# A two-layer network behind banded attention: the second down product of the last two tiles as seven half-block products

### What does this kernel compute?

```python
def _moe_ref(x, w_in, w_out, s, b):          # first layer, d_ff = 2048
    h = x @ w_in
    r = np.maximum(h, 0.0)
    return ((s * (r * r) + b) @ w_out).astype(np.float32)

def _moe2_ref(x, w_in, w_out, alpha):        # second layer, d_ff = 2048
    h = x @ w_in
    g = np.maximum(h, 0.0) + alpha * np.minimum(h, 0.0)
    return (g @ w_out).astype(np.float32)

x = attn_out.transpose(0, 2, 1, 3).reshape(B * S, H * D)
out = _moe2_ref(_moe_ref(x, ...), ...)
```

### Which lines change?

- The down product of tiles 2 and 3 is made of seven products of half blocks for each pair of hidden blocks. Each product has three units of 128 rows, and each unit three matmuls with 256 moving columns. Four products of a pair (`live`) run behind the pair's up product. Three (`deferred`) run after the tile's last pair: their token factors are kept in SBUF, and they add onto the banks of the live ones after those were copied out (`keep_total`). `join` adds the copies and banks up to the output.
- The weight factors of these seven products are made once, in tile 1 (`down_step`, `down_high`, `keep_plain`, `keep_sums`), kept in DRAM, and loaded back in tiles 2 and 3 through a ring of 14 buffers of 256 KB (`load_down`). The ring and the late token factors lie where `w_out` lay.
- The token factors: `pair_sum` makes four sums for each pair, and `live_high`, `live_low`, `late_high` and `late_low` split them, where `quarter_high` and `quarter_low` split the four quarters before.
- The lower branch of the activation moves from VectorE to ScalarE, as two instructions (`below`), except in the first pair of tile 1 and the first pair of tile 2.
- The order of work on each engine follows from this.

The core of the diff:

```diff
+    HALF = DM // 2
+    LIVE, LATE, RING = 4, 3, 14
+    NV = NW - 2
+    K_V = 2 * PER
+    TURNS = (LIVE + LATE) * PER
+    EVENTS = LIVE * PER + LATE * PER // 2
...
+    TILE_ORDER = [(i, c) for c in range(PER - 2) for i in range(LIVE)]
+    TILE_ORDER += [(0, PER - 2), (1, PER - 2), (2, PER - 2), (0, PER - 1), (3, PER - 2)]
+    TILE_ORDER += [(i, PER - 1) for i in range(1, LIVE)]
+    TILE_ORDER += [(4, c) for c in range(PER)] + [(5, 0), (5, 1)] + [(6, c) for c in range(PER)]
+    TILE_ORDER += [(5, c) for c in range(2, PER)]
+    AT = {entry: n for n, entry in enumerate(TILE_ORDER)}
...
+    def by_act(k):
+        return k not in (PER, K_V)
+    STEPS = 8 * PER
+    FIRST_STEPS, NEXT_STEPS = 5, 4
+    def steps(k, group):
+        if not PER < k < K_V:
+            return range(0)
+        at = (FIRST_STEPS + NEXT_STEPS) * (k - PER - 1)
+        cut = (at, at + FIRST_STEPS, at + FIRST_STEPS + NEXT_STEPS)
+        if k == K_V - 1:
+            cut = (at, at + FIRST_STEPS + 1, STEPS)
+        return range(cut[group], cut[group + 1])
...
+            def keep_plain(m, j):
+                r, h = ((0, 0), (1, 0), (1, 1))[j]
+                f = 2 * m + r
+                sp.wait_ge(*split_count(NP + f))
+                sp.dma_start(down_factors[m, (0, 3, 5)[j]].rearrange("p (w n) -> p w n", w=2),
+                             w_out[:, :, f, HALF * h:HALF * (h + 1)].bitcast(F32)).then_inc(plain_kept[j], 16)
+            def keep_sums(k, group):
+                for step in steps(k, group):
+                    if step % 8 in (2, 4, 5, 7):
+                        keep_sum(step // 8, (2, 4, 5, 7).index(step % 8))
+            def keep_sum(m, j):
+                sp.wait_ge(down_made, 8 * m + (3, 5, 6, 8)[j])
+                sp.dma_start(down_factors[m, (2, 6, 4, 1)[j]], down_part[j]).then_inc(sums_kept[j], 16)
+            def load_down(q):
+                v, at = divmod(q, TURNS)
+                i, c = TILE_ORDER[at]
+                if q >= RING:
+                    sp.wait_ge(f_used, q - RING + 1)
+                else:
+                    for j in range(3):
+                        sp.wait_ge(plain_kept[j], 16 * PER)
+                    if q < 12:
+                        sp.wait_ge(pair_down, K_V - 2)
+                    else:
+                        sp.wait_ge(rows_done, 2 * NOB)
+                if v == 0:
+                    for j in range(4):
+                        sp.wait_ge(sums_kept[j], 16 * (c + 1))
+                sp.dma_start(w_ring[q % RING].bitcast(F32), down_factors[c, i]).then_inc(w_here[q % RING], 16)
+            def next_down(q):
+                if q + RING < TURNS * NV:
+                    load_down(q + RING)
...
+            def live(k, i):
+                v, c = divmod(k - K_V, PER)
+                q = live_turn(k, i)
+                pe.wait_ge(f_ready, event(q))
+                pe.wait_ge(w_here[q % RING], 16 * (q // RING + 1))
+                if c == 0:
+                    if v == 0:
+                        pe.wait_ge(rows_act, 2 * NOB)
+                    elif i == 0:
+                        pe.wait_ge(joined, 7 * v - 2)
+                    elif i == 2:
+                        pe.wait_ge(joined, 7 * v)
+                for u in range(3):
+                    for m, (gi, wi) in enumerate(((0, 0), (0, 1), (1, 0))):
+                        mm = pe.matmul(unit(i, u), parts[q % 8][:, gi, u * 128:(u + 1) * 128],
+                                       w_ring[q % RING][:, HALF * wi:HALF * (wi + 1)],
+                                       start=(c == 0 and opens(i, u) and m == 0), stop=(c == PER - 1 and m == 2),
+                                       skip_group_check=True)
+                mm.then_inc(f_used, 1)
+            def deferred(v, d, c):
+                q = turn(v, LIVE + d, c)
+                pe.wait_ge(f_ready, event(q))
+                pe.wait_ge(w_here[q % RING], 16 * (q // RING + 1))
+                if c == 0:
+                    pe.wait_ge(total_kept, 8 * v + 2 * d + 2)
+                    if d == 1:
+                        pe.wait_ge(joined, 7 * v + 1)
+                for u in range(3):
+                    for m, (gi, wi) in enumerate(((0, 0), (0, 1), (1, 0))):
+                        mm = pe.matmul(unit((0, 2, 0)[d], u), parts[q % 8][:, gi, u * 128:(u + 1) * 128],
+                                       w_ring[q % RING][:, HALF * wi:HALF * (wi + 1)],
+                                       start=False, stop=(c == PER - 1 and m == 2), skip_group_check=True)
+                mm.then_inc(f_used, 1)
...
-            for k in range(1, NK):
+            for k in range(1, K_V + 1):
                 multiply(k, 0)
                 multiply(k, 1)
                 for n in range(NOB):
                     gathers(k - 1, n)
                     if n + 2 < 7:
                         multiply(k, n + 2)
-            for n in range(NOB):
-                gather(NK - 1, n)
+            for k in range(K_V + 1, NK):
+                tile, c = divmod(k - K_V, PER)
+                if c == 0:
+                    multiply(k, 0)
+                    multiply(k, 1)
+                    deferred(tile - 1, 1, 2)
+                    deferred(tile - 1, 1, 3)
+                    multiply(k, 2)
+                    multiply(k, 3)
+                    deferred(tile - 1, 1, 4)
+                    deferred(tile - 1, 1, 5)
+                    multiply(k, 4)
+                    deferred(tile - 1, 1, 6)
+                    multiply(k, 5)
+                    multiply(k, 6)
+                    deferred(tile - 1, 1, 7)
+                else:
+                    multiply(k, 0)
+                    multiply(k, 1)
+                    live(k - 1, 0)
+                    multiply(k, 2)
+                    multiply(k, 3)
+                    live(k - 1, 1)
+                    multiply(k, 4)
+                    live(k - 1, 2)
+                    multiply(k, 5)
+                    multiply(k, 6)
+                    if c == PER - 1:
+                        live(k, 0)
+                    live(k - 1, 3)
+                if c == PER - 1:
+                    for i in range(1, LIVE):
+                        live(k, i)
+                    for n in range(PER):
+                        deferred(tile, 0, n)
+                    deferred(tile, 1, 0)
+                    deferred(tile, 1, 1)
+                    for n in range(PER):
+                        deferred(tile, 2, n)
+            for n in range(2, PER):
+                deferred(NV - 1, 1, n)
...
+            def below(k, n):
+                f = 2 * (k % PER) + QUARTERS[n][1]
+                p, at = k - PER, under[PLACE[n] % 2]
+                if n == 1:
+                    of = product_bank(k, 5)[:, 0:TILE]
+                    act.wait_ge(product, 7 * k + 6)
+                else:
+                    of = hidden(k, n)
+                    act.wait_ge(quarter_made, 3 * p + (1, None, 2, 3)[n])
+                act.wait_ge(h_active, 4 * k + (PLACE[n] - 1 if by_act(k - 1) or n else 0))
+                act.activation(at, of, ACT.Relu, scale=-1.0).then_inc(h_under, 1)
+                act.wait_ge(h_under, 4 * sum(map(by_act, range(PER, k))) + PLACE[n] + 1)
+                act.activation(at, at, ACT.Copy, scale=alpha[:, f:f + 1]).then_inc(h_below, 1)
...
+            def live_high(k, i):
+                q, p = live_turn(k, i), k - K_V
+                if i == 2:
+                    act.wait_ge(s_sums, 4 * p + 1)
+                else:
+                    act.wait_ge(h_active, 4 * k + (1, 2, None, 4)[i])
+                slots_free(q, q)
+                act.activation(parts[q % 8][:, 0], live_factor(i), ACT.Copy).then_inc(f_hi, 1)
+            def late_high(v, d, c):
+                q = turn(v, LIVE + d, c)
+                act.wait_ge(s_sums, 4 * (PER * v + c + 1) + (3, 4, 2)[d])
+                slots_free(q, q + 1)
+                act.activation(parts_two[q % 8 // 2][:, 0], late_two[d][c], ACT.Copy).then_inc(f_hi, 1)
+            def keep_total(v, n):
+                i, c = ((0, PER - 1), (2, PER - 1), (4, PER - 1), (6, PER - 1))[n]
+                act.wait_ge(f_used, turn(v, i, c) + 1)
+                if n == 0:
+                    if v == 0:
+                        act.wait_ge(rows_stored, 16 * NOB)
+                    else:
+                        act.wait_ge(out_stored, 64 * v)
+                bank = 3 if n == 1 else 0
+                to = total[(0, 2, 1, 3)[n]]
+                act.activation(to[:, 0:2 * HALF], rows_bank[bank][:, :], ACT.Copy).then_inc(total_kept, 1)
+                if n < 2:
+                    act.wait_ge(f_used, turn(v, (1, 3)[n], PER - 1) + 1)
+                act.activation(to[:, 2 * HALF:3 * HALF], rows_bank[bank + 1][:, 0:HALF], ACT.Copy).then_inc(total_kept, 1)
...
+            def down_high(g):
+                m, at = divmod(g, 8)
+                if at in (0, 1, 3, 6):
+                    j = (0, 1, 3, 6).index(at)
+                    act.wait_ge(down_made, g + 1)
```

(182 more changed lines are left out.)

330 lines of the change are left out of this document (262 added, 68 removed).

### What does the profiler show before the change?

One profiled execution on the slowest core, in us unless ns is written; L12 is line 12 of the kernel. 1 busy time (PEld: TensorE's weight loads), 2 busy tenths in 40 slices (PEclk: granted clock), 3 DMA queues, 4 the chain that ended last, 5 costly groups with the idle time before them and its releaser, 6 DMA issues.

```text
span 841.4 us, 14787 instructions
## 1 busy us (share of the span) xinstructions
PE 835.1 (99%) x5462; PEld 774.1 (92%) x5462; DVE 531.7 (63%) x1286; ACT 363.2 (43%) x889; POOL 14.7 (2%) x30
## 2 busy tenths in 40 slices
PE   8999999999999999999999999999999999999998
PEld 7999999999999999999999998888898898898887
DVE  7776676667667376667678565668554566554543
ACT  7666565565565344444445432235322234221221
POOL 6000000000000000000000000000000000000000
PEclk9999999999999999999999999999999999999999
DMA  6844368876454632787867765454654344644402
GB/s 233 266 159 146 113 207 301 287 229 219 157 170 139 222 118 76 270 267 272 267 213 244 245 199 157 143 142 123 225 157 119 113 125 113 191 122 115 121 4 76
DMA packets 81464, 148.58 MB, mean 177 GB/s; under 512 B 8432, under 2 KB 25584, under 8 KB 81392
## 3 DMA queue, kind: packets, MB, share of 16 engines
q1 hardware_dynamic: 81392, 147.63, 54.4%
HBM read 107.23 MB, written 40.37 MB: 175 GB/s over the span
## 4 chain that ended last, share of the span: by engine, by line
PE 98%; DMA 1%; DVE 1%; issue 0%; POOL 0%; SPq 0%; DVEq 0%; ACT 0%
PE hid L728 27%; PE hid L660 16%; PE acc L690 16%; PE acc L779 16%; PE acc L754 5%; PE bank_x L779 4%; PE bank_y L779 4%; PE bank_x L809 2%; PE bank_x L800 2%; PE bank_y L758 1%; PE bank_x L758 1%; PE bank_x L864 1%; PE bank_y L864 1%; DMA plain_mem<-in_qk 1%; PE bank_x L728 0%; PE bank_y L728 0%
## 5 line engine op out<-in xcount | busy, mean ns | idle before, releaser
L728 PE MATMUL hid<-split_mem 128*128 128x384 f32 x1302 | 256.2, 335 | 0.0
L728 PEld LDWEIGHTS hid<-split_mem 128*128 128x128 f32 x1302 | 228.3, 188 | 14.3
L779 PE MATMUL acc<-w_out,split_mem 128*128 128x512 f32 x576 | 148.3, 393 | 0.0
L660 PE MATMUL hid<-split_mem 128*128 128x384 f32 (+2 forms) x780 | 147.2, 337 | 0.0
L690 PE MATMUL acc<-split_mem,w_out 128*128 128x384 f32 x768 | 145.1, 337 | 0.0
L1061 ACT ACTIVATE split_mem<-plain_mem 128x384 fp32r<-128x384 f32 x128 | 67.3, 526 | 159.7 <-DVE plain_mem L1470 158.6
L660 PEld LDWEIGHTS hid<-split_mem 128*128 128x128 f32 x780 | 133.3, 188 | 2.5 <-issue 2.4
L690 PEld LDWEIGHTS acc<-split_mem,w_out 128*128 128x128 f32 x768 | 133.1, 188 | 1.2 <-issue 0.2
L779 PEld LDWEIGHTS acc<-w_out,split_mem 128*128 128x128 f32 x576 | 106.7, 188 | 16.9
L1453 DVE TENSOR_TENSOR plain_mem<-hid,plain_mem 128x384 f32<-128x384 f32 x72 | 40.1, 557 | 118.1 <-ACT plain_mem L1044 68.9
L1483 DVE TENSOR_TENSOR split_mem<-plain_mem,split_mem 128x384 fp32r<-128x384 f32 x128 | 70.8, 553 | 34.6 <-ACT split_mem L1061 34.2
(11 more groups left out here) (134 smaller groups left out, 891.0 us busy)
## 6 DMA issues: line engine op xcount, KB each, us to landing
split_mem<-factors_scratch SPq DMA_DIRECT2D x224, 256.0 KB, 2.9
factors_scratch<-plain_mem SPq DMA_DIRECT2D x88, 256.0 KB, 2.9
plain_mem<-in_qk SPq DMA_DIRECT2D x15, 640.0 KB, 5.7
plain_mem<-in_v SPq DMA_DIRECT2D x18, 512.0 KB, 4.1
plain_mem<-in_w_in_a SPq DMA_DIRECT2D x24, 256.0 KB, 3.2
factors_scratch<-split_mem SPq DMA_DIRECT2D x24, 256.0 KB, 3.4
plain_mem<-x_scratch SPq DMA_DIRECT2D x8, 768.0 KB, 5.5
out<-plain_mem SPq DMA_DIRECT2D x17, 256.0 KB, 3.5
```

Of the source, the lines that this page charges most:

```text
L660: mm = pe.matmul(hid[f % 2][:, at], w_in[:, f, wi, dc, :], x[t % 2][:, xi, dc, at], start=(dc == 0 and n == 0), stop=(dc == ND - 1 and n = ...
L728: mm = pe.matmul(product_bank(k, n)[:, 0:TILE], ring[k % 2][:, n, wi, cc * 128:(cc + 1) * 128], xc[n][:, xi, cc * TILE:(cc + 1) * TILE], s ...
L779: mm = pe.matmul(rows_bank[a][:, :], gq[k % 2][j][:, gi, a * 128:(a + 1) * 128], w_out[:, wi, 2 * c + j, :], start=(c == 0 and j == 0 and ...
```

### What were the times without the change?

| | before |
|---|---|
| time, median of 3 runs (lowest to highest) | 843.31 us (843.09 to 843.37) |
| the profiled execution: its own time | 843.27 us |
| the profiled execution: span | 841.4 us |
| TensorE matmul busy | 835.1 us (99%), 5462 matmuls |
| VectorE busy | 531.7 us (63%) |
| ScalarE busy | 363.2 us (43%) |
| DMA | 148.58 MB, mean 177 GB/s; highest of 40 slices 301 GB/s |
| granted TensorE clock | full in all 40 slices |
| chain that ended last | TensorE 98% |

### Did it help?

The kernel now needs 0.66% more time.

The change makes the kernel slower: 848.85 us (median of four runs, 847.85 to 849.39) against 843.2 us, a ratio of 1.0066 (95% interval 1.0051 to 1.0080). The profiled execution spans 846.6 us, where it was 841.4.

A forecast was written before the change was run, and what follows sets the result against it. The prediction took TensorE to bound the kernel where the change acts: 15.7 us saved in matmul issue less about 5.5 us given back makes it 10 us faster, 833 us, with a range of 828.5 to 841 us.

The forecast's parts named there:

- factor making fills VectorE and ScalarE further: In tile 1: making factors loads both engines more and its stores raise DMA traffic, costing 0 to 3 us.
- 270 GB/s in tile 1 and 245 GB/s in tiles 2 and 3: DMA rates estimated with the factor stores (168 before) and the loads back (103 in the last tile before); the latter judged bearable.
- The saving: Tiles 2 and 3: each drops 288 512-column matmuls and adds 504 256-column ones, about 15.7 us less TensorE time in all.
- 4 to 5 us to waits in tiles 2 and 3: Given back: 1 to 2 us of engine waits over 16 pairs, and about 1.5 us twice at tile ends.
- The rival at 848 us: Ring falling behind or short matmuls at 0.14 us takes back 20 us or more; slower by over 0.2%: chance 0.10.
- the 5.5 us that the forecast gives back elsewhere: Total of the expected losses, from waits, tile ends and tile 1, taken off the 15.7 us saving: about 5.5 us.

### Why was the prediction wrong?

**The main cause.** The forecast was 833 us, 10 us faster; the kernel took 848.85 us, 5.7 us slower. The cost is in tile 1, where the weight factors are made: it takes 141.2 us instead of 125.1, while tiles 2 and 3 together gain 11.8 us. With the factor-making arithmetic left out, and the sync queue's waits for it with it, but all loads and stores kept, the kernel took 834.2 us. With that arithmetic in another place of the same queues, the lower branch of the activation back on VectorE in tile 1, and the weight pieces asked for earlier, it took 832.75 us with all of the change's work.

**The step that failed: "factor making fills VectorE and ScalarE further", with its stores put at "0 to 3 us".** Tile 1 lost 16.1 us. The forecast counted operations against the length of a pair only for tiles 2 and 3 (8.4 us of VectorE in 11.6), where this came out: pairs there keep to 11.57 us. For tile 1 it counted nothing and took the two engines to have room. They had: VectorE was busy for only 65% of tile 1 and ScalarE for 61%, and yet TensorE waited 10.6 us, 8.8 of it for ScalarE's bank copies. The two engines hand each quarter of a pair to each other several times, and each runs its program in order. ScalarE's copy of a finished bank stood behind high parts that waited for VectorE's sums, which stood behind weight splits; it came up to 1.9 us late in a normal pair, and some 4.8 us late in the last one, where two factor splits for the next tile stand ahead of it too.

That this is order and not the amount of work is shown by two versions with the same work on each engine, both with the lower branch on VectorE in tile 1. In the change's order VectorE is busy for 105 us of tile 1 and ScalarE for 57, and the kernel takes 844.88 us. With the factor making in three groups, the third copy ahead of a high part and the sync queue's requests moved, they are busy for 101 and 54 us, TensorE doesn't wait in tile 1 at all, and the kernel takes 832.75 us. What no run shows is an order that takes the loss away with the lower branch on ScalarE, as the change has it; in the two orders tried with three groups it made the kernel slower (855.42 and 859.14 us).

The Trainium skill, "Perfetto Trace Analysis", section "Tensor Engine Instruction", says that VectorE and ScalarE are strict FIFO while TensorE can pull weight loads ahead. For ScalarE this trace agrees: it sat idle for 1.02 us in front of a high part while the bank that the operation behind it was to copy had been finished for 0.6 us and more.

**The lower branch on ScalarE: not named as a cost in the forecast.** It seemed to relieve VectorE. In tile 1 with the factor making left out, it costs 1.5 us of the tile (127.1 against 125.6 us). With the factor making in the change's order it costs 4.0 us of the kernel's time (848.85 against 844.88 us), and with the factor making in three groups and the early loads 19.2 us (855.42 against 836.19 us; tile 1 takes 146.0 against 128.4 us). In that last version VectorE waited 1.31 us for the two ScalarE operations of one quarter, and TensorE waited 10.3 us for ScalarE's copies and 6.3 us for VectorE's sums. Why the cost grows so much in that order isn't taken apart further. In tiles 2 and 3, where the lower branch is on ScalarE as well but no factors are made, all but the first and last pairs keep to 11.57 us, but for one of 12.05.

**The half clock: not in the forecast.** After the 4.06 us wait in tile 1's last pair the clock was granted at 1.2 GHz for 3.4 us, which made one group of six matmuls 1.2 us longer and the product behind it 0.4 us. In all, that pair took 6.3 us more than before.

**DMA: right for the change, for an incomplete reason.** The forecast took 270 GB/s in tile 1 and 245 GB/s in tiles 2 and 3 as bearable; the change had 251, 300 and 210 GB/s in the three. Leaving the seven stores of a pair out changed nothing (849.21 us), and the best version runs at 286 and 297 GB/s in tiles 1 and 2 without a wait for the ring. But with the lower branch on VectorE and the factor making in three groups, asking for the weight pieces half a pair earlier, and for the first stores, was worth 7.3 us (843.82 to 836.48 us): the place in the sync queue counted, not the bytes.

**The saving: right in its mechanism, near in its number by two errors that cancel.** The forecast's cost of 0.117 us for a 256-column matmul with weights of its own came from matmuls between wider ones. In tile 2 nine in a row took 1.06 us, 0.118 each, and over tiles 2 and 3 the mean distance of starts is 0.119 us with pauses left out, where a 512-column one took 0.231 before. So doubling the number of weight loads cost next to nothing, but 576 of the wide ones less and 1008 of the narrow ones more save about 13 us, not 15.7. On the other side the forecast gave back 4 to 5 us to waits in tiles 2 and 3, and all pauses of TensorE there come to about 1 us. The two together make the measured 11.8 us, and that this is about 15.7 less 4 is luck.

**The rival at 848 us did not occur, though its number did.** It had short matmuls at 0.14 us or a ring that falls behind; neither shows. Its 848 us is also 843.3 less 15.7 plus 20, without the 5.5 us that the forecast gives back elsewhere; with them it would be 853. That the kernel took 848.85 us is no support for it.

The Trainium skill, "Perfetto Trace Analysis", section "Identifying the Most-Contended Engine", calls the busy share of the weight loads, their durations added up over the window, a better measure of what is left on TensorE than the matmuls' busy time. Here the added durations rise from 94% of tile 2 to 129%, more than the whole window, and the time in which at least one load is under way from 90% to 98%, while the cost of a column rises by 3%. So in this trace it didn't mark the limit; the spacing of the starts did.

### What carries over to other kernels?

When work is put between operations that free a bank or a buffer, don't ask whether the engines have room for it by their busy share; walk the in-order programs of both engines and ask, for each operation that frees something, what stands ahead of it and what that waits for. Place such copies and sums ahead of anything that waits for another engine, and fill an engine's waits with operations that are ready. Moving an operation to the less busy engine adds two hand-overs to a chain, and where two engines already alternate, this can cost more than the work it takes off: here it took 12 us of VectorE's work out of tile 1 and cost 4 us. A DMA request is an operation of an in-order queue too: ask for the next input before the stores that wait for late results.

### What did the runs show of the hardware?

An ACTIVATE of 128x384 with its scale from memory (the second instruction of `below`, a column of `consts`) takes 617 ns, and one with constant scale on the same shape (the first instruction of `below`) 525 ns. The Trainium skill, "ScalarE: Activation LUTs", section "What ACT_TABLE_LOAD costs", gives about 93 ns for each such pointer operand; the difference here is 92 ns (the two differ in their function too, Copy and Relu).

The granted clock fell to 1.2 GHz for 3.4 us at a wait of TensorE of 4.06 us in the change. In the version with only the lower branch back on VectorE it did so twice in tile 1, the second time behind a wait of 3.6 us, the first time behind one of 1.9 us. In six other versions it fell as well, and each time a wait of at least 1.85 us stood beside it. But in the three groups with early loads and the lower branch on ScalarE it didn't fall in tile 1 with waits of 1.89 and 1.83 us. What decides in these short cases stays open.

In a row of this kernel's matmuls, each with weights of its own, one of 256 columns took 0.118 to 0.119 us from start to start, one of 384 columns 0.174 us and one of 512 columns 0.231 us, all at 2.4 GHz.
